# Two chunks' attention scores and products regrouped inside a recurrent-attention and mixture-of-experts kernel

**Trace summary.** One profiled execution on the slowest core, in us unless ns is written; L12 is line 12 of the kernel. 1 busy time (PEld: TensorE's weight loads), 2 busy tenths in 40 slices (PEclk: granted clock), 3 DMA queues, 4 the chain that ended last, 5 costly groups with the idle time before them and its releaser, 6 DMA issues.

```text
span 383.1 us, 8871 instructions
## 1 busy us (share of the span) xinstructions
PE 372.5 (97%) x3056; PEld 338.6 (88%) x3056; DVE 285.5 (75%) x630; ACT 155.4 (41%) x281; POOL 137.5 (36%) x114
## 2 busy tenths in 40 slices
PE   8999999999999999999999999999999999999993
PEld 6899999999999999999999656789999999999982
DVE  7799899988897997868878568798546764647440
ACT  6556313212322221241441254368525852555530
POOL 2999784911760570100004006303332233223231
PEclk9999999999999999999999999999999999999998
DMA  7999603302500330500038484799874287111011
GB/s 218 328 329 285 212 22 113 112 21 67 157 36 21 110 110 26 181 3 22 21 97 286 134 308 144 264 372 305 301 277 151 87 277 284 43 34 43 26 45 43
DMA packets 32923, 56.67 MB, mean 148 GB/s; under 512 B 3294, under 2 KB 20484, under 8 KB 32753
## 3 DMA queue, kind: packets, MB, share of 16 engines
q1 hardware_dynamic: 30576, 49.84, 39.9%
q0 software_dynamic: 2304, 6.30, 5.3%
HBM read 51.41 MB, written 5.51 MB: 149 GB/s over the span
## 4 chain that ended last, share of the span: by engine, by line
PE 91%; DVE 5%; issue 1%; DMA 1%; ACT 1%; POOL 0%; SPq 0%; POOLq 0%; DVEq 0%; ACTq 0%
PE bank L1039 18%; PE bank L935 7%; PE bank L937 7%; PE bank L936 7%; PE bank L1367 5%; PE bank L1339 5%; PE bank L1375 5%; PE bank L1371 5%; PE bank L1343 5%; PE bank L1346 5%; PE bank L1356 3%; PE bank L953 3%; PE bank L1268 3%; PE bank L1245 3%; PE bank L984 2%; PE bank L974 2%
## 5 line engine op out<-in xcount | busy, mean ns | idle before, releaser
L1039 PE MATMUL bank<-xnT_hi,parts 128*128 128x256 f32 x432 | 65.3, 287 | 0.5 <-ACT xnT_hi L726 0.2
L1677 DVE SCALAR_TENSOR_TENSOR stage<-stage 128x384 f32<-128x384 f32 x81 | 60.7, 791 | 0.1
L1039 PEld LDWEIGHTS bank<-xnT_hi,parts 128*128 128x128 f32 x432 | 56.6, 191 | 2.0 <-ACT xnT_hi L726 0.5
L733 ACT ACTIVATE parts<-bank 128x512 fp32r<-128x512 f32 x36 | 21.5, 597 | 90.6 <-PE bank L1039 90.5
L667 POOL DMA_INDIRECT out_y<-late x14 | 20.5, 1462 | 93.9 <-DVE late L1964 93.9
L935 PE MATMUL bank<-parts 128*128 128x384 f32 x144 | 49.3, 342 | 0.0
L937 PE MATMUL bank<-parts 128*128 128x384 f32 x144 | 48.2, 335 | 0.0
L936 PE MATMUL bank<-parts 128*128 128x384 f32 x144 | 48.2, 334 | 0.0
L813 ACT ACTIVATE parts<-stage (+1 forms) x32 | 46.2, 1485 | 0.4 <-DMA stage<-in_w 0.4
L1933 DVE TENSOR_TENSOR parts<-stage,parts x24 | 41.1, 1755 | 4.9 <-ACT parts L813 4.2
L1039 PE MATMUL bank<-xnT_lo,parts 128*128 128x256 f32 x216 | 37.4, 282 | 0.0
(11 more groups left out here) (257 smaller groups left out, 732.6 us busy)
## 6 DMA issues: line engine op xcount, KB each, us to landing
stage<-in_w SPq DMA_DIRECT2D x36, 768.0 KB, 6.7
stage<-in_w_ch SPq DMA_DIRECT2D x6, 768.0 KB, 7.8
arena<-in_k_t SPq DMA_DIRECT2D x12, 224.0 KB, 3.2
arena<-in_r_t SPq DMA_DIRECT2D x12, 224.0 KB, 3.1
arena<-in_v_rows SPq DMA_DIRECT2D x12, 192.0 KB, 3.9
arena<-in_k_rows SPq DMA_DIRECT2D x12, 192.0 KB, 3.2
x_rows<-stage SPq DMA_DIRECT2D x12, 192.0 KB, 1.9
arena<-in_r_rows SPq DMA_DIRECT2D x10, 192.0 KB, 3.3
```

The costliest lines, as they stand in the source:

```text
L733: act.activation(hT_hi[:, 2 * q:2 * q + 2, :].rearrange("p a t -> p (a t)"), bk[6 + q % 2][:], ACT.Relu).then_inc(h_hi_ready, 1)
L1039: mm = pe.matmul(acc, w[:, k, at], x[:, k, :], start=start and k == 0, stop=stop and k == KD - 1, skip_group_check=first and q == 0)
L1677: dve.scalar_tensor_tensor(spent[n % NSPENT], x2[t % 2], 1.0, wgr[e], ALU.mult, ALU.mult, accum_out=lg[:, t, e:e + 1]).then_inc(s_spent, 1)
```

**Starting point.**

- Time, median of 3 runs: 385.69 us (385.58 to 385.9)
- The profiled execution: 384.97 us, its span 383.1 us, granted TensorE clock 0.996
- TensorE busy: 372.5 us, 97% of the span
- TensorE weight load busy: 338.6 us, 88%
- VectorE busy: 285.5 us, 75%
- ScalarE, GpSimd busy: 155.4 us (41%), 137.5 us (36%)
- Chain that ended last, by engine: PE 91%, DVE 5%, issue 1%, DMA 1%, ACT 1%

**Computes.**

```python
for t in range(S):
    kt, vt, rt = (k[:, :, t], v[:, :, t], r[:, :, t])
    cur = np.einsum('bhd,bhe->bhde', u[None] * kt, vt)
    y[:, :, t] = np.einsum('bhd,bhde->bhe', rt, state + cur)
    state = w[None, :, :, None] * state + np.einsum('bhd,bhe->bhde', kt, vt)
...
xn = (x - mu) / np.sqrt(var + 1e-06) * g_ln
ch = np.maximum(xn @ w_ch1, 0.0) @ w_ch2
return (x + ch).astype(np.float32)
...
logits = np.einsum('bsd,de->bse', x, w_gate)
local_gate = 1.0 / (1.0 + np.exp(-np.einsum('bsd,de->bse', x, w_local).squeeze(-1)))
...
    fresh_e = int(np.argmax(logits[b, s]))
    if s == 0 or local_gate[b, s] < 0.5:
        e = fresh_e
    else:
        e = prev_e if prev_e >= 0 else fresh_e
...
    h = np.maximum(x[b, s] @ w1[e], 0.0)
    out[b, s] = p[e] * (h @ w2[e])
```

**Patch.** TensorE computes the scores of both next chunks behind the turning of the normalised rows (`turn_xn`), into banks 6 and 7 for the first chunk and 2 and 3 for the second; before, the first chunk's were computed there and the second's between the hidden pairs. Gain, state product and score product of both chunks run one after the other behind the third hidden pair (`chunks`), with a bank of rows for each chunk (4 and 5); before, they stood behind the third and the fifth pair. Group 1 is taken out of TensorE's loop; it has its scores behind its first hidden pair. VectorE masks the first chunk's scores behind the low parts of the turned rows and the second's behind the first hidden low parts. Its 18 gate products per group are split by the table `GATES_AT`; in the groups 1 to 3 the table's last number leaves 7, 3 and 3 of them for behind the next turned rows' low parts. ScalarE's decay of the second chunk's state moves from behind the fourth hidden pair to behind the second.

```diff
@@ -54,6 +54,7 @@
...
 NSPENT = 6
+GATES_AT = {1: (4, 4, 5, 6, 7, 11), 2: (1, 2, 3, 5, 7, 15), 3: (2, 3, 4, 6, 8, 15), 4: (2, 3, 5, 7, 9, 18)}
 HI_DONE = {0: 1, 1: 2, 2: 3, 4: 4}
@@ -753,13 +754,15 @@
...
                 decay(g * 2 + 2, 0)
+                if not first:
+                    decay(g * 2 + 3, 1)
                 hidden(g, range(2, 3))
...
                     round_piece(4)
-                decay(g * 2 + 3, 1)
+                    decay(3, 1)
                 hidden(g, range(4, 5))
@@ -940,11 +943,10 @@
...
                     pe.wait_ge(rdec_ready, c + 1)
-                if isinstance(c, int) and c < 4 and c >= 2 or u:
-                    if not isinstance(c, int) or c >= 2:
-                        pe.wait_ge(masked_ready, c * 2)
-                elif not isinstance(c, int) or c:
-                    pe.wait_ge(state_ready, c)
+                if isinstance(c, int) and 2 <= c <= 4:
+                    pe.wait_ge(masked_ready, c * 2)
+                elif u and not (isinstance(c, int) and c == 1):
+                    pe.wait_ge(state_ready, c - 1)
                 for p in range(NP_):
@@ -966,12 +968,12 @@
...
 
-            def from_state(c, u):
+            def from_state(c, u, bank, before):
                 pe.wait_ge(state_ready, c - 1)
-                pe.wait_ge(x_ready, c)
+                pe.wait_ge(x_ready, before)
                 for p in range(NP_):
                     for rows in HALVES:
-                        mm = pe.matmul(bk[4][rows, p * PD:(p + 1) * PD], rT[u][:, p, rows], state[u][:, p, :],
+                        mm = pe.matmul(bank[rows, p * PD:(p + 1) * PD], rT[u][:, p, rows], state[u][:, p, :],
                                        start=p == 0, stop=False, skip_group_check=True)
@@ -1008,15 +1010,24 @@
...
 
-            def chunk(c, u, n_lg, ends):
-                if ends:
-                    pe.wait_ge(state_ready, c)
-                    pe.wait_ge(masked_ready, c * 2 + 2)
-                    gain(c, u, bk[3])
-                if n_lg is not None:
-                    pe.wait_ge(x2_ready, n_lg)
-                from_state(c, u)
+            def first_chunk(c, u):
+                pe.wait_ge(state_ready, c)
+                gain(c, u, bk[3])
+                from_state(c, u, bk[4], c)
                 from_scores(c, u, bk[4], scT[0])
+
+            def chunks(g, ends):
+                c = g * 2 + 2
+                pe.wait_ge(masked_ready, c * 2 + 4)
+                pe.wait_ge(x2_ready, g * 2)
+                for u in range(2):
+                    if ends:
+                        pe.wait_ge(state_ready, c)
+                        gain(c + u, u, bk[3 - u])
+                    else:
+                        pe.wait_ge(s_rows[u], R_FIRST[u] + R_LOADS * (c // 2))
+                    from_state(c + u, u, bk[4 + u], c)
+                    from_scores(c + u, u, bk[4 + u], scT[u])
 
@@ -1074,6 +1085,7 @@
...
                     if not isinstance(g, int) or g >= 1:
+                        pe.wait_ge(x_ready, NT if isinstance(g, int) and g >= NG - 2 else g * 2 + 4)
                         pe.wait_ge(x2_ready, g * 2 - 1)
@@ -1125,32 +1137,34 @@
...
                 first = isinstance(g, int) and g == 0
-                n_lg = None if first else g * 2
 
...
                     hidden(g, range(0, 2))
-                    scores(g * 2 + 2, 0, bk[0:2])
+                    scores(2, 0, bk[0:2])
                     hidden(g, range(2, 3))
-                    chunk(g * 2 + 2, 0, n_lg, ends)
+                    first_chunk(2, 0)
                     hidden(g, range(3, 5))
-                    scores(g * 2 + 3, 1, bk[0:2])
+                    scores(3, 1, bk[0:2])
                     hidden(g, range(5, NHP))
-                    chunk(g * 2 + 3, 1, n_lg, ends)
+                    first_chunk(3, 1)
                 else:
-                    hidden(g, range(0, 3))
-                    chunk(g * 2 + 2, 0, n_lg, ends)
-                    scores(g * 2 + 3, 1, bk[0:2])
-                    hidden(g, range(3, 5))
-                    chunk(g * 2 + 3, 1, n_lg, ends)
-                    hidden(g, range(5, NHP))
+                    if isinstance(g, int) and g == 1:
+                        hidden(g, range(0, 1))
+                        scores(4, 0, bk[0:2])
+                        scores(5, 1, bk[2:4])
+                        hidden(g, range(1, 3))
+                    else:
+                        pe.wait_ge(masked_ready, g * 4 + 6)
+                        hidden(g, range(0, 3))
+                    chunks(g, ends)
+                    hidden(g, range(3, NHP))
                 rows_out(g, 0)
...
                 if not first and ends:
-                    scores(g * 2 + 4, 0, bk[2:4])
+                    scores(g * 2 + 4, 0, bk[6:8])
+                    scores(g * 2 + 5, 1, bk[2:4])
                 rows_out(g, 1)
-                if first:
-                    scores(4, 0, bk[2:4])
 
@@ -1175,7 +1189,8 @@
...
             pe.wait_ge(s_gw, 16)
-            with pe.Fori(1, NG - 2) as g:
+            group(1)
+            with pe.Fori(2, NG - 2) as g:
                 group(g)
@@ -1461,8 +1476,8 @@
...
                     dve.wait_ge(score_mm, c * 2 + half + 1)
-                    if not isinstance(c, int) or c >= 2:
-                        dve.wait_ge(y_mm, c)
+                    if c >= 2:
+                        dve.wait_ge(y_mm, c if c < 5 else c - 1)
                     dve.tensor_tensor(sc[:, NP_ * half:NP_ * (half + 1), :],
@@ -1666,6 +1681,8 @@
...
             def gates(t, columns):
+                if not columns:
+                    return
                 dve.wait_ge(x2_ready, t + 1)
@@ -1677,39 +1694,36 @@
...
 
+            def some(t0, at, end):
+                gates(t0, range(at, min(end, E + 1)))
+                gates(t0 + 1, range(max(at - E - 1, 0), max(end - E - 1, 0)))
+
             def group(g, ends=True):
-                t0, t1 = (g - 1) * 2, (g - 1) * 2 + 1
-                if g > 1:
-                    gates(t0, range(4, 5))
+                t0 = (g - 1) * 2
+                c0, c1 = g * 2 + 2, g * 2 + 3
+                a, b, c, d, e, f = GATES_AT[g]
+                some(t0, 4 if g == 1 else 0, a)
                 hidden(g, range(0, 1))
-                if not ends:
-                    coefs(g * 2 + 2, 0)
-                masked(g * 2 + 2, bk[2:4], scT[0])
-                gates(t0, range(5 if g > 1 else 4, 7))
+                if g == 1:
+                    masked(c0, bk[0:2], scT[0])
+                masked(c1, bk[2:4], scT[1])
+                some(t0, a, b)
                 hidden(g, range(1, 2))
-                if ends:
-                    coefs(g * 2 + 2, 0)
-                gates(t0, range(7, 8))
+                coefs(c0, 0)
+                coefs(c1, 1)
                 hidden(g, range(2, 3))
-                if ends:
-                    new_state(g * 2 + 2, 0, bk[3])
-                rows_of(g * 2 + 2, 0, bk[4])
-                if not ends:
-                    coefs(g * 2 + 3, 1)
-                masked(g * 2 + 3, bk[0:2], scT[0])
-                if ends:
-                    coefs(g * 2 + 3, 1)
-                gates(t0, range(8, E + 1))
+                for chunk, u in ((c0, 0), (c1, 1)):
+                    if ends:
+                        new_state(chunk, u, bk[3 - u])
+                    rows_of(chunk, u, bk[4 + u])
+                some(t0, b, c)
                 hidden(g, range(3, 4))
-                gates(t1, range(0, 1))
+                some(t0, c, d)
                 hidden(g, range(4, 5))
-                if ends:
-                    new_state(g * 2 + 3, 1, bk[3])
-                rows_of(g * 2 + 3, 1, bk[4])
                 means(g + 1)
-                gates(t1, range(1, 2))
+                some(t0, d, e)
                 hidden(g, range(5, NHP))
-                gates(t1, range(2, E + 1))
+                some(t0, e, f)
                 rows_done(g)
@@ -1718,8 +1732,12 @@
...
                 turned(g + 1)
-                if g < NG - 2:
-                    gates(g * 2, range(0, 4))
+                if 0 < g < NG - 2:
+                    masked(g * 2 + 4, bk[6:8], scT[0])
+                if g == 0:
+                    gates(0, range(0, 4))
+                elif g < NG - 2:
+                    some(g * 2 - 2, GATES_AT[g][-1], 2 * (E + 1))
                 elif g == NG - 2:
...
                 residual(g, 1)
```

**After the run.** Run time went down by 0.59%.

The changed kernel takes 383.34 us (median of 6 runs, 382.18 to 384.2) against 385.98 us for the kernel before beside it: 0.9941 of its time, 95% interval 0.9921 to 0.9961, that is 1.5 to 3.0 us less. The profiled execution of after took 384.20 us, the slowest of its six, and the one of before 384.97 us, faster than all of its six; the two spans (382.3 and 383.1 us) alone understate the difference.

What follows compares the result with a forecast made beforehand. TensorE was taken to bound the kernel from the second group of two chunks to the fifth. Four interruptions fewer at 0.18 us give 0.73 us: 385.69 - 0.73 = 384.96, forecast as 384.9 us, range 383.8 to 386.3.

Steps and rivals of the forecast that it cites:

- an interruption costs about 0.18 us: TensorE's hidden products: runs of 36 and 18 after an f32 run take 4.49 and 2.34 us, not 4.31 and 2.15.
- the return to the weight products: TensorE, going back from small f32 attention products to rounded weight products: four interruptions fewer, 0.73 us saved, all on the path.
- whether one or two chunks' scores stand before it: Row stage, first product behind scores: 0.37 us against 0.17, so 0.20 us there, for one or two chunks' scores alike.
- Nothing else should move the end: Whole kernel: beyond the 0.73 us, no change; VectorE's gate products keep their number, 0.55 us each.
- nine instead of seven: Group 4, gate products behind the last low parts: VectorE 1.1 us later, just fitting its 1.17 us of idle time.
- The strongest way to a slower end: Gate products beside GpSimd's work, 2.23 us instead of 0.55, stall TensorE 1 to 2 us in some groups: 387.5 us; slower 0.20.

**Why the prediction was wrong.**

The forecast was 384.9 us, range 383.8 to 386.3; the measured 383.34 us lie below it, and the saving, 2.64 us with an interval of 1.5 to 3.0 us, was more than twice the 0.73 us that was forecast. (On another chip 383.90 us lie just inside the range, but the saving of 2.02 us there is also far more than forecast.) The direction and the mechanism that was named, fewer borders between TensorE's weight products and the small attention products, were right as far as they went; a term of the sum was missing.

**The main cause.** The change makes one block of small products out of two: two chunks' scores stand together and two chunks' products stand together. In the trace that is worth 1.98 us of TensorE's time between group 0's last rows and the end of group 4 (131.41 us before, 129.43 us after), and with the two kernels on another chip the medians differed by 2.02 us (385.92 and 383.90 us). The three places add up:

| Saved | each | times | us |
|---|---|---|---|
| Return to hidden products: one run of 54 takes 6.67 us, runs of 36 and 18 take 4.49 + 2.34 us (group 1: 0.17) | 0.16 | 4 | 0.65 |
| Entry into a chunk's products: first product kind 0.36 us instead of 0.49 us (0.68 instead of 0.81 us in group 4) | 0.13 | 4 | 0.52 |
| Scores: two chunks 1.99 us instead of 2 x 1.09 us | 0.19 | 4 | 0.76 |
| Sum | | | 1.93 |

**The step that failed: "an interruption costs about 0.18 us".** The forecast took four such interruptions away. It read the price of one from the hidden products behind it, and took that for the whole. Its own term, the return to the weight products, was nearly exact: 0.73 us forecast, 0.65 us measured. But the small products themselves also take longer where their kind begins, a term that the sum left out, and there 1.28 us of the 1.93 us lay: 0.52 us at chunks' products behind hidden products, and 0.76 us at the second chunk's scores. The second chunk's scores had stood directly behind the first chunk's score products and took 1.09 us there, as scores do behind turned rows or rows; only behind other scores do they take 0.90 us. So their part isn't a border with weight products at all, and counting interruptions could not find it. The sentence that TensorE pays the same behind the rows "whether one or two chunks' scores stand before it" was true of the product behind (0.37 us in both kernels) and hid from view that the second chunk's scores cost 0.90 us instead of 1.09. Two runs that each put one border back show the full price: with a hidden pair between the two chunks' products TensorE needs 1.20 us more in four groups, with the second scores inside the row products 1.22 us more in three, and both runs took 385.05 us where the changed kernel took 383.90 us. By the return alone they would have added 0.7 and 0.6 us. TensorE's time in the traces tells the full price from the return alone; the medians of 12 runs agree with it and would tell it less surely.

**What else was offered as a cause and fell.** With VectorE's new spread of gate products alone, in the old order, the kernel took 386.37 us against 386.09 us for the kernel before beside it, and with group 1 taken out of TensorE's loop alone 385.94 us. Ordering the products of both chunks by kind (both gains, then both products from the state, then both from the scores) left their block at 4.04 against 4.05 us, so changes among these three kinds cost nothing that shows; what counts is the border with the weight products and the one with the scores. The Trainium skill, "TensorEngine Tiling (Array Packing)", Key Properties, says that a change of the tiling mode drains TensorE. The trace agrees at the border between 128x128 products and the smaller ones, where 0.13 us at the entry and 0.16 us at the return show, and 0.19 us show where scores (48x128) begin; it shows nothing at the changes between weights of 128x48, 112x64 and 128x64 elements, which the order by kind made fewer without gaining. Whether a drain is what these border times are, no run here shows.

**"Nothing else should move the end"** held for the undisturbed run. Of VectorE's gate products nine instead of seven stand behind the last low parts of group 4; as forecast this fitted, and the residual there still waits for TensorE, at 180.81 us. What the forecast did not look at is group 1, where VectorE has four gate products and a residual ahead of the first low part, and the gate products wait for a load of 1.5 MB. With that load issued a little later the kernel before took 386.49 us against 385.78 us: TensorE stood still for 0.44 us in front of the third hidden pair, and with slower first products behind the pause lost 0.68 us. The changed kernel with the same later load took 383.43 us and lost nothing, though its first low part came just as late (56.37 against 56.33 us), because both chunks' scores now stand ahead of that pair, which so begins at 57.41 us instead of 56.63 us. With the regrouping but the old spread, one run in which the rows landed 1.6 us later than in the run beside it began group 2 1.0 us late: 0.27 us lost at that first low part and 0.75 us behind it, where the old spread has four more gate products ahead of low parts. So the new order protects against a small delay of the load; that the new spread protects against a larger one is read from this single trace and was not tested. How often a late landing costs the kernel before time in ordinary runs was not measured; it may be part of what the first comparison (2.64 us between medians) shows beyond 1.98 us, as may the scatter of the end.

**The strongest way to a slower end** that the forecast named, a gate product stretched beside GpSimd's work that holds up TensorE, is real, but not in the kernel that was made. It appears where the new spread stands in the old order: there products of 2.24 and 2.60 us stand ahead of low parts in group 3, which gets 0.70 us longer. In the changed kernel such products also occur (1.35 to 2.14 us for five of them in group 3), and low parts were still in time, since the groups 2 and 3 take 32.53 and 32.52 us, both 0.5 us less than the 33.02 us before.

**What to carry to other kernels.**

The price of interleaving two kinds of products on TensorE is paid on both sides of the border, and a border can lie between two small kinds as well: compare the block's own length as the second of two with its length when it stands alone, as well as the first products behind it. Here both sides together are about 0.3 us for a chunk's products and 0.4 us for a chunk's scores, and on this kernel, whose chain is 90% TensorE, all of it came back in the time. Where small products must go in between, put them together. Then look at what the engine that feeds them has ahead of each part that is awaited: the new order changes when each part is needed, some earlier and some, like the first low part of group 1 here, later.

**What was not expected of the hardware.**

- Of the small products only the scores carried an extra 0.19 us behind other small products too: 1.09 us behind the turned rows and behind score products, and 0.90 us as the second of two scores. Their weights are 48 x 128 elements in the profile, where gain, state and score products have 128 x 48, 112 x 64 and 128 x 64 and cost each other nothing that shows. Whether the rows, the columns or something else makes the difference was not separated.
- The stretch between the last output instruction and the end of the span was 3.3 us in one profile and 5.1 us in another of the same kernel, 4.2 us in that of the kernel before (383.1 - 378.86), and between 3.3 and 5.2 us in all eleven profiles. One profiled span can't settle a difference of 2 us; the time up to a common instruction can, since from the start of group 1 to the residual of group 4 the changed kernel took 129.43, 129.42 and 129.42 us in three profiles, one of them with the later gate rows.
- A transfer that TensorE doesn't await itself set its time through VectorE's order: with the first gate product 0.63 us later, the first low part came 1.10 us later (56.33 against 55.23 us) and TensorE lost 0.68 us.
